# Attention and two MLP stages: two products for the row of maxima, last output tile and keys at 64, ScalarE's order and the token numbers' sends changed

## The edit

`max_row` has two products where it had four: the maxima of tiles 0 and 2 are put in rows MROW (96), those of tiles 1 and 3 in row BLK (64), and that of tile 4 in row BLK / 2 (32), so ScalarE copies the row in three instructions where it had two. ScalarE does this copy before the high part of q, not between those of q and k. The scores' piece of the keys of tile 4 is computed for 64 keys, not 128 (for heads from 3 on), and the outputs' products of that tile contract over 64 keys. The first of the three products of output tile 2 is put in front of the maxima of tile 3. The load of v stands ahead of the copies of the parts in SyncE's program. GpSimd sends the token numbers of the first group in two groups of five (at heads 21 and 24), where it sent two at each of five heads from 23 on; those of the second group stay.

```diff
--- before.py
+++ after.py
@@ -155,7 +155,9 @@
         v_tr = [sb(att, f"v_tr{i}", [P, SP_], F32) for i in range(2)]
         gates = sb(att, "gates", [P, DC, WN], F32)
         gate_raw = sb(att, "gate_raw", [P, DC, G2], F32)
-        negmax = [sb(att, f"negmax{i}", [P, FULL, MROW + 2], F32R) for i in range(2)]
+
+        negmax = [sb(att, f"negmax{i}", [P, 2, MROW + 2], F32R) for i in range(2)]
+        MAX_AT = [(0, MROW), (0, BLK), (1, MROW), (1, BLK), (0, BLK // 2)]
         ident_r = sb(att, "ident_r", [P, P], F32R)
         rsum = sb(att, "rsum", [P, 2, NT], F32)
         head_lg = sb(att, "head_lg", [P, NT, G2], F32)
@@ -374,7 +376,9 @@
         HOT_AT = (30, 31)
 
         IN_FRONT = 2
-        SEND_AT = [STEP_AT[0][8] + 4, STEP_AT[0][8] + 4 + NT]
+
+        SEND_AT = {STEP_AT[0][8] + 2: range(NT), STEP_AT[0][8] + 5: range(NT, NK)}
+        SEND_FROM = STEP_AT[1][8] + 1
 
         FIRST_AT = (5, 6, 7, 9)
 
@@ -537,16 +541,16 @@
                                  ).then_inc(noise_loaded[b], 16)
 
             for h in range(2, BH):
+                pair = h // 2
+                if h >= 6 and h % 2 == 0:
+                    load_v(pair - 1)
                 copy_parts(h)
-                pair = h // 2
                 if h == 3:
                     load_v(1)
                 if h % 2 == 0:
                     if pair + 1 < PAIRS:
                         load_qk(pair + 1)
                         load_vt(pair + 1)
-                    if h >= 6:
-                        load_v(pair - 1)
                 elif h >= 7:
                     store_x(pair - 3)
                 if h % H == 7:
@@ -757,16 +761,18 @@
 
             for h in range(4, BH):
                 low_parts(h)
-                for b, at in enumerate(SEND_AT):
-                    if at <= h < at + NT:
-                        send(b, (2 * (h - at), 2 * (h - at) + 1))
+                if h in SEND_AT:
+                    send(0, SEND_AT[h])
+                if h >= SEND_FROM:
+                    send(1, (2 * (h - SEND_FROM), 2 * (h - SEND_FROM) + 1))
                 if h >= 6 and h % 3 == 0 and (h - 6) // 3 < WPE:
                     split((h - 6) // 3)
-                for b, at in enumerate(SEND_AT):
-                    if at <= h < min(at + NT, BH - 1):
-
-                        pool.wait_ge(tokens_sent, 16 * NK * b + 32 * (h - at + 1))
-            send(1, range(2 * (BH - SEND_AT[1]), NK))
+
+                if h in SEND_AT:
+                    pool.wait_ge(tokens_sent, 16 * SEND_AT[h][-1] + 16)
+                if SEND_FROM <= h < BH - 1:
+                    pool.wait_ge(tokens_sent, 16 * NK + 32 * (h - SEND_FROM + 1))
+            send(1, range(2 * (BH - SEND_FROM), NK))
 
             def gather(cols, j, known=N):
 
@@ -879,8 +885,12 @@
 
                 r = h % RING
                 act.wait_ge(row_out, h + 1)
-                a.activation(q_aux[MROW:MROW + 1, r, 0:512], bank[MROW:MROW + 1, ROW_BANK, :], ACT.Copy)
-                a.activation(q_aux[MROW:MROW + 1, r, 512:S], bank[BLK:BLK + 1, ROW_BANK, 0:BLK], ACT.Copy
+
+                row = q_aux[MROW:MROW + 1, r, 0:FULL * P].rearrange("p (n i q) -> p n i q", n=2, i=2)
+                for i, at in enumerate((MROW, BLK)):
+                    a.activation(row[:, :, i, :], bank[at:at + 1, ROW_BANK, 0:2 * P].rearrange("p (n q) -> p n q", n=2),
+                                 ACT.Copy)
+                a.activation(q_aux[MROW:MROW + 1, r, FULL * P:S], bank[BLK // 2:BLK // 2 + 1, ROW_BANK, 0:BLK], ACT.Copy
                              ).then_inc(row_placed, 1)
 
             def exps(h):
@@ -920,10 +930,9 @@
                     act.wait_ge(ident_made, 1)
                     a.activation(ident_r[:], ident[:], ACT.Copy).then_inc(ident_ready, 1)
             for h in range(3, BH + 3):
+                max_row(h - 3)
                 if h < BH:
                     high_q(h)
-                max_row(h - 3)
-                if h < BH:
                     high_k(h)
                 exps(h - 3)
                 if h in SOFTPLUS_AT:
@@ -1125,8 +1134,8 @@
                 dve.wait_ge(max_ready, 4 * h + n + 1)
                 if n == 0 and h >= 2:
                     dve.wait_ge(row_out, h - 1)
-                at = (t, MROW) if t < FULL else (0, BLK)
-                d.reduce_max(negmax[h % 2][:, at[0], at[1]:at[1] + 1], max_view(t), AX.X, negate=True).then_inc(max_done, 1)
+                n, at = MAX_AT[t]
+                d.reduce_max(negmax[h % 2][:, n, at:at + 1], max_view(t), AX.X, negate=True).then_inc(max_done, 1)
 
             def v_gates(pair):
 
@@ -1626,8 +1635,8 @@
                     pe.wait_ge(row_placed, h)
                 else:
                     pe.wait_ge(ident_ready, 1)
-                for t in range(FULL):
-                    last = t_.matmul(bank[0:MROW + 2, ROW_BANK, t * P:(t + 1) * P], negmax[h % 2][:, t, :],
+                for n in range(2):
+                    last = t_.matmul(bank[0:MROW + 2, ROW_BANK, n * P:(n + 1) * P], negmax[h % 2][:, n, :],
                                      ident_r[:], start=True, stop=True)
                 last.then_inc(row_out, 1)
 
@@ -1646,13 +1655,15 @@
                         pe.wait_ge(exp_done, 4 * h + n - 2)
                     for c, q0, q1 in ST_PIECES[n]:
                         at = ex_at(c, q0)
-                        view, keys = st_view(h, n, at, at + q1 - q0), slice(c * P, (c + 1) * P)
+
+                        m = P if c < FULL or h < 3 else BLK
+                        view, keys = st_view(h, n, at, at + q1 - q0)[0:m], slice(c * P, c * P + m)
                         t_.matmul(view, k_hl[:, r, keys], q_lh[:, r, q0:q1], start=True, stop=False)
                         last = t_.matmul(view, k_aux[0:MROW + 1, r, keys], q_aux[0:MROW + 1, r, q0:q1],
                                          start=False, stop=True)
                     last.then_inc(st_ready, 1)
 
-            def outputs(h, tiles):
+            def outputs(h, tiles, part=None):
 
                 pair, i = h // 2, h % 2
                 for t in tiles:
@@ -1664,10 +1675,10 @@
                         if h >= 2:
                             pe.wait_ge(o_done, h - 1)
                     pe.wait_ge(exp_done, 4 * h + (1, 2, 3, 4, 4)[t])
-                    for c in range(t + 1):
-                        at, v_at = ex_at(c, t * P), (i * NT + c) * ON
-                        last = t_.matmul(bank[:, O_BANK + i, t * ON:t * ON + WN], ex[h % 2][:, at:at + P],
-                                         v_all[pair % 2][:, v_at:v_at + WN], start=c == 0, stop=c == t)
+                    for c in range(*part or (0, t + 1)):
+                        at, v_at, keys = ex_at(c, t * P), (i * NT + c) * ON, P if c < FULL else BLK
+                        last = t_.matmul(bank[:, O_BANK + i, t * ON:t * ON + WN], ex[h % 2][0:keys, at:at + P],
+                                         v_all[pair % 2][0:keys, v_at:v_at + WN], start=c == 0, stop=c == t)
                 if t == FULL:
                     last.then_inc(pv_ready, 1)
 
@@ -1680,10 +1691,11 @@
                     max_row(h + 1)
                 if out_:
                     outputs(h, (0, 1))
+                    outputs(h, (2,), (0, 1))
                 if more:
                     maxima(h + 2, (3,))
                 if out_:
-                    outputs(h, (2,))
+                    outputs(h, (2,), (1, 3))
                 if now:
                     scores(h + 1, (0,))
                 if h == BH - 2:
```

## The program it belongs to

```python
# q, k, v: (4, 8, 576, 64)
scores = scale * np.matmul(q, k.transpose(0, 1, 3, 2))
mask = block_i >= block_j                       # blocks of 64 tokens
scores = np.where(mask, scores, -1000000000.0)
scores = scores - np.max(scores, axis=-1, keepdims=True)
attn = np.exp(scores)
attn = attn / (np.sum(attn, axis=-1, keepdims=True) + 1e-09)
x = np.matmul(attn, v)                          # then (2304, 512)
# mixture of experts: top 2 of x @ w_gate + log1p(exp(x @ w_noise)) * noise
# out[token] += weight * (relu(x[token] @ w1[e]) @ w2[e])
# dense: h = x @ w_in; g = h * clip(h + 3, 0, 6) / 6; out = g @ w_out
```

## Baseline

| | before |
|---|---|
| median of 3 runs | 1139.55 us |
| the profiled execution's own time | 1140.0 us |
| its span in the profile | 1138.2 us |
| TensorE (PE) busy | 1115.3 us, 98% of the span |
| VectorE (DVE) busy | 500.1 us, 44% |
| ScalarE (ACT) busy | 408.9 us, 36% |
| GpSimd (POOL) busy | 252.7 us, 22% |
| chain that ended last | PE 96%, DVE 3%, ACT 1% |
| product for the row of maxima (L1630) | 128 instructions, first at 13.2 us, last at 237.3 us; 98 columns of weights, 128 moving |
| PE in the first 385 us, waiting for DVE's maxima | 4.5 us in 4 places, 1.8 us the longest |
| PE in the first 385 us, waiting for GpSimd or for a load of v | none listed |
| granted TensorE clock | 1.00 in every stretch asked for |

### One profiled run, no edit

How to read it: one execution, slowest core, us unless ns; L and a number is a source line. 1 busy time by engine, 2 the same in 40 slices (tenths; PEclk the granted TensorE clock), 3 DMA queues, 4 the chain that set the end, 5 groups by cost and what they waited for, 6 DMA issues and landing times.

```text
span 1138.2 us, 18246 instructions
## 1 busy us (share of the span) xinstructions
PE 1115.3 (98%) x6632; PEld 1025.8 (90%) x6633; DVE 500.1 (44%) x1038; ACT 408.9 (36%) x762; POOL 252.7 (22%) x326
## 2 busy tenths in 40 slices
PE   5999999999999999999999999999999999999998
PEld 5999999999889898989998999899999999999997
DVE  6556565768334343434343433544333333333222
ACT  5555555534223332323332333333223222222222
POOL 8566567721110101010101012510010100100000
PEclk9999999999999999999999999999999999999999
DMA  8888777534534343534343735511101110100000
GB/s 191 208 230 191 186 167 165 125 119 147 175 131 167 113 174 104 174 111 166 120 166 120 164 123 150 204 55 38 48 19 47 38 47 18 37 28 0 28 1 28
DMA packets 88703, 128.62 MB, mean 113 GB/s; under 512 B 33532, under 2 KB 43004, under 8 KB 88640
## 3 DMA queue, kind: packets, MB, share of 16 engines
q1 hardware_dynamic: 76128, 96.06, 29.5%
q0 software_dynamic: 7280, 21.77, 6.5%
q10 hardware_dynamic: 5232, 9.96, 3.0%
HBM read 87.52 MB, written 31.06 MB: 104 GB/s over the span
## 4 chain that ended last, share of the span: by engine, by line
PE 96%; DVE 3%; ACT 1%; issue 1%; DVEq 0%; ACTq 0%
PE bank L1551 25%; PE bank L1553 24%; PE bank L1552 24%; PE bank L1669 9%; PE bank L1585 3%; PE bank L1651 2%; PE bank L1650 2%; PE bank L1715 2%; PE bank L1598 2%; PE bank L1630 1%; PE bank L1847 1%; DVE negmax L1129 1%; PE bank L1618 0%; DVE k_aux L1089 0%; ACT xth L933 0%
## 5 line engine op out<-in xcount | busy, mean ns | idle before, releaser
L1522 DVE SCALAR_TENSOR_TENSOR gg<-tt,bank 128x384 f32<-128x384 f32 x96 | 53.2, 554 | 198.6 <-ACT tt L1059 198.6
L1059 ACT ACTIVATE tt<-bank 128x384 f32<-128x384 f32 x96 | 47.2, 492 | 229.1 <-PE bank L1553 227.5
L1669 PE MATMUL bank<-v_aug,ex 128*128 128x128 f32 x960 | 129.3, 277 | 0.0
L1669 PEld LDWEIGHTS bank<-v_aug,ex 128*128 128x128 f32 x960 | 121.8, 192 | 2.3
L1129 DVE TENSOR_REDUCE negmax<-bank 128x1 fp32r<-128x576 f32 (+4 forms) x160 | 83.5, 540 | 82.3 <-PE bank L1585 79.5
L773 POOL DMA_INDIRECT xg<-x_rows,idx x37 | 35.2, 952 | 321.7 <-DVE xtl L1392 313.1
L892 ACT ACTIVATE ex<-bank 128x448 f32<-128x448 f32 (+2 forms) x128 | 61.0, 502 | 84.9 <-PE bank L1651 84.9
L1398 DVE SCALAR_TENSOR_TENSOR ht1l<-bank,ht1h 128x384 fp32r<-128x384 f32 (+1 forms) x64 | 31.4, 490 | 119.5 <-ACT ht1h L937 119.4
L1398 DVE SCALAR_TENSOR_TENSOR ht0l<-bank,ht0h 128x384 fp32r<-128x384 f32 (+1 forms) x64 | 31.4, 490 | 111.9 <-ACT ht0h L937 109.7
L937 ACT ACTIVATE ht1h<-bank 128x384 fp32r<-128x384 f32 (+1 forms) x64 | 28.0, 438 | 145.5 <-PE bank L1553 145.5
L1551 PE MATMUL bank<-xth,wa 128*128 128x256 f32 (+1 forms) x252 | 78.2, 310 | 1.6 <-issue 1.1
(11 more groups left out here) (234 smaller groups left out, 2918.1 us busy)
## 6 DMA issues: line engine op xcount, KB each, us to landing
stage<-in_moe_w SPq DMA_DIRECT2D x64, 512.0 KB, 3.9
y_slots<-gb SPq DMA_DIRECT2D x42, 256.0 KB, 3.8
k_raw<-in_k_t SPq DMA_DIRECT2D x30, 288.0 KB, 5.2
y_slots<-ybuf ACTq DMA_DIRECT2D x15, 512.0 KB, 3.6
v_tr<-in_v_t SPq DMA_DIRECT2D x16, 288.0 KB, 5.2
q_raw<-in_q_t SPq DMA_DIRECT2D x15, 288.0 KB, 4.1
k_aux<-k_hl SPq DMA_DIRECT2D x30, 144.0 KB, 2.9
q_lh<-q_aux SPq DMA_DIRECT2D x30, 144.0 KB, 3.4
```

The costliest lines, as they stand in the source:

```text
L1059: a.activation(tt[:], bank[:, 3 + f % 4, 0:T2], ACT.Relu, bias=0.5, scale=1.0 / 6.0).then_inc(relu_ready, 1)
L1522: d.scalar_tensor_tensor(out=gg[f % 2][:], in0=tt[:], scalar=1.0, in1=bank[:, 3 + f % 4, 0:T2], op0=ALU.min, op1=ALU.mult).then_inc(g_read ...
L1669: last = t_.matmul(bank[:, O_BANK + i, t * ON:t * ON + WN], ex[h % 2][:, at:at + P], v_all[pair % 2][:, v_at:v_at + WN], start=c == 0, sto ...
```

## A guess before measuring

TensorE was taken as the limit, busy 79.91 of 80 us in mid-attention. Savings of 6.4 and 1.5 us, together 7.9, less 1 us taken off, gave 1139.55 - 7.9 + 1.0 = 1132.7 us, range 1130.6 to 1136.6 us.

## On the chip

The kernel needs nearly the same time, 0.14% more.

The changed kernel takes 1140.64 us, the median of 22 runs (1140.08 to 1141.29); before takes 1138.92 us, also over 22 runs (1138.05 to 1140.58). The ratio is 1.0014, with a 95% interval of 1.0009 to 1.0020: slightly slower, by 1.7 us, where 6.9 us less was forecast. The profiled execution took 1140.36 us, its span is 1138.3 us.

A forecast was written before the change was run, and what follows sets the result against it.

The forecast's parts named there:

- the outputs' product of the fifth key tile over 64 rows: Attention outputs on TensorE: loads and moves as many columns as before, so it changes the time by nothing.
- The row of maxima: TensorE's maxima row in each of 32 heads: two fewer products at 0.10 us each, 6.4 us less.
- The scores' piece for 64 keys: Scores on TensorE in 29 heads: about 0.025 us less for each of two products, 1.5 us less.
- 1 us taken off for the start and for VectorE's heads: Gain cut by 1 us for heads where VectorE's routing ends last and the start, where TensorE is not full.
- VectorE's first reduction: Ends just when TensorE wants its bank; the moved output product fills the 0.2 us left, so no wait.
- ScalarE's row: ScalarE's three copies of the maxima take about 0.2 us more, but end before TensorE wants them: no wait.
- the loads of v and the sends: v's load order and token-number sends: off the path, since TensorE waited for neither before.
- the strongest way to a slower kernel: ScalarE's later exponentials make TensorE wait 0.35 us in 29 heads: 10 us lost, 1142.8 us; chance of slower overall 0.03.

## Afterwards

### Why the forecast of a gain failed

The forecast was 1132.7 us, 6.9 us less than before. The measured time is 1140.64 us, 1.7 us more than before's 1138.92 us.

**The main cause: the outputs' product of the fifth key tile over 64 rows costs 11.1 us.** The forecast put this term at nothing, because the product loads and moves as many columns as before. That step failed. A turn, below, is the time from the start of one head's row of maxima on TensorE to the start of the next head's; turns with the products for the gates are about 1.1 us longer than plain ones. With this product alone put back to 128 rows, the changed kernel falls from 1140.64 to 1129.59 us; and with this product alone taken into the kernel of before, 1138.63 us become 1149.81 us. The trace shows how. The load of 64 rows is no slower (184 ns against 192 ns for 128 rows, from these two groups of the changed kernel's weight loads from 45 to 240 us; the columns are count, then busy us and mean ns, then idle before them):

```profile
L1680 PEld LDWEIGHTS bank<-v_aug,ex 128*128 128x128 f32 x759 | 97.6, 192 | 2.6
...
L1680 PEld LDWEIGHTS bank<-v_aug,ex 64*128 64x128 f32 x54 | 7.9, 184 | 3.3
```

But it is not started behind the product in front of it. It starts 0.32 us after the last load of 128 rows, where the pace is 0.11 us, and the next load of 96 rows again starts 0.30 us after it. That is 0.21 + 0.19 us beyond the pace in each of 32 heads; the plain turn is 0.38 us shorter without them (6.58 against 6.20 us). Over 96 rows instead of 64 the gaps vanish and the kernel takes 1128.79 us, so the cause is neither a row count that differs from its neighbours' nor the reading of a part of the rows. Whether it is 64 rows exactly, or any count up to some number below 96, was not tried.

The Trainium skill, on its page "TensorEngine Tiling (Array Packing)", in "Key Properties", says that changing the tiling mode, and not just the tile, drains TensorE; and under "Performance Considerations" it puts a contraction of 64 in the mode of two row tiles. By that rule, products of 128, 98, 97 and 96 rows share a mode and one of 64 does not: the traces agree, with 0.11 us between loads among the former and 0.30 to 0.32 us at each change to or from 64. The same section puts 64 columns of weights in a mode of two column tiles; read the same way, the scores' pieces for 64 keys would change the mode too, and here the trace does not agree, for no such gap stands beside them (below). The page "TensorE: Matmul & The Clock Gate" of the Trainium skill, in its step on LDWEIGHTS, says that a load's time follows its columns and not its rows. The 184 ns and 192 ns agree.

Only the gap and its dependence on the rows were measured. That the array empties is the page's word for it; no row here shows the array itself.

**The row of maxima, forecast at 6.4 us less, came out near that, but not by itself.** Its four loads took 0.40 us up to the next group's load, the two take 0.21 us: 0.19 us a head, 6.1 us in all. With only the 64-row product and the 64-key scores put back, the plain turn is 6.21 us where before had 6.44 us. But the shorter row shortens nothing in its own stretch. From the load of the maxima in front of the row to the load of the maxima behind it is 1.39 us in both kernels, and in both the second load starts 0.05 to 0.06 us after VectorE's reduction ends. What became shorter is the stretch after that, up to the scores' first load: 0.90 us before, 0.67 us now. Two loads of an output product have moved from there into the room that the row left. Kernel before, then changed kernel (timeline):

```profile
157.35 0.30 PEld L1585 LDWEIGHTS bank<-k_aux,q_aux 96*128 96x128 f32 x2
...
157.93 0.76 DVE L1129 TENSOR_REDUCE negmax<-bank 128x1 fp32r<-128x576 f32 x1 [1.41 <-PE bank L1585]
...
158.74 0.19 PEld L1585 LDWEIGHTS bank<-k_aux,q_aux 96*128 96x128 f32 x1
...
159.64 0.19 PEld L1650 LDWEIGHTS bank<-q_lh,k_hl 128*128 128x128 f32 x1
```

```profile
157.79 0.30 PEld L1594 LDWEIGHTS bank<-k_aux,q_aux 96*128 96x128 f32 x2
...
158.36 0.76 DVE L1138 TENSOR_REDUCE negmax<-bank 128x1 fp32r<-128x576 f32 x1 [1.79 <-PE bank L1594]
...
159.18 0.19 PEld L1594 LDWEIGHTS bank<-k_aux,q_aux 96*128 96x128 f32 x1
...
159.85 0.19 PEld L1661 LDWEIGHTS bank<-q_lh,k_hl 128*128 128x128 f32 x1
```

These rows suggest that the shorter row alone would have ended in a wait for VectorE; that kernel was not run.

**The scores' piece for 64 keys, forecast at 1.5 us less, was too large.** With the outputs over 128 rows, putting it back to 128 keys cost 0.2 us in time (1129.77 against 1129.59 us, not resolved) and 0.01 to 0.05 us a turn, about 1 us at most. Its 64 are columns of the weights, not rows, and no gap stands beside it: its loads start at 152.44 and 152.62 us and the next group at 152.68 us. Before, with 128 columns, the first two starts were 0.18 us apart as well, and the next group came 0.11 us later instead of 0.06 us (timeline):

```profile
202.37 0.19 PEld L1650 LDWEIGHTS bank<-q_lh,k_hl 128*128 128x128 f32 x1
202.55 0.19 PEld L1651 LDWEIGHTS bank<-q_aux,k_aux 97*128 97x128 f32 x1
202.66 0.30 PEld L1585 LDWEIGHTS bank<-k_aux,q_aux 96*128 96x128 f32 x2
```

So one of the two steps is 0.05 us shorter, where the forecast took 0.025 us off each, and the turn shows only a part of it.

**1 us taken off for the start and for VectorE's heads was wrong in sign.** Those two places gained. With the outputs over 128 rows the second row of maxima starts at 22.09 us, against 23.39 us before, and the turn that took 7.59 us before, at 200 us, takes 6.19 us. Without the 64-row product the change is worth 9.0 us (1138.63 to 1129.59 us), where the forecast made it 6.9 us. The gain in that one turn is luck of timing: in the kernel of before with the 64-row product alone the wait is gone too (that turn takes 6.83 us, the plain turn of that kernel). What starts the second row earlier was not found; ScalarE's order is not it (22.10 us with the old one).

**No wait was expected after VectorE's first reduction, at ScalarE's row, or at the loads of v and the sends.** In the ordinary turns the profile lists none. The reduction ends at 151.43 us and the load of the next maxima starts at 151.48 us, so there is no room left there; the row is placed 0.35 us before TensorE wants it; the first exponential starts at 153.11 us, 0.96 us after the scores' first load, where before it was 0.84 us, and no turn grew by it. With the outputs over 128 rows, ScalarE's old order gives 1129.95 us and the new one 1129.59 us. The route that the forecast named as the strongest way to a slower kernel, exponentials that start later because ScalarE makes both high parts behind the row, was thus not the one that came; the kernel became slower by another. What the load of v and the grouped sends are worth by themselves was not run.

The two profiled executions differ by 0.36 us, and the last row of maxima starts 0.35 us later after the change, so the attention has all of that. The medians differ by 1.7 us: the profiled execution of before, at 1140.0 us, was 1.1 us above its median, that of the changed kernel 0.3 us below its own, and where in them that lies was not found.

### What to carry to other kernels

A smaller contraction on TensorE is not a smaller cost: price the change to it and back from it, by the distance between the starts of weight loads, before and behind. Where operands above the needed rows are zero anyway, keep the full rows (or 96): the loads of 64 rows were 0.11 us apart like those of 128, so no run here shows a saving that would pay for two changes of 0.2 us. When work is taken out in front of a wait, move other work into its place. When an engine is full and gets through fewer instructions in the same time, look at the spacing of its loads, since busy time as modelled covers such gaps.

### What the runs showed of the hardware

- A product over 64 rows between products over 128 and 96 rows costs 0.40 us beyond its pace (0.38 us of a plain turn); over 96 rows it costs nothing extra. Narrowing a load to 64 columns has no such price, and little gain: the load takes 137 ns where 128 columns take 190 ns, and the turn is 0.01 to 0.05 us shorter.
- Two small VectorE operations were about four times longer while GpSimd was at work on the low parts. In the same traces VectorE's operations that read a bank were not longer then (its reductions of 576 columns took 0.76 us with GpSimd busy or idle). In the kernel before, near 204 us, with GpSimd in a subtraction (timeline):

```profile
204.59 1.59 POOL L721 TENSOR_TENSOR k_hl<-k_raw,k_hl 64x288 fp32r<-64x288 f32 x2
...
204.66 0.81 DVE L1182 TENSOR_TENSOR lg<-sp,nz 128x40 f32<-128x40 f32 x1
...
205.51 0.72 DVE L1183 TENSOR_TENSOR lg<-lg,logits 128x40 f32<-128x40 f32 x1
```

In the changed kernel the same two steps, in a stretch in which GpSimd had been idle for 6.71 us, waiting for the addresses (timeline):

```profile
205.13 0.20 DVE L1191 TENSOR_TENSOR lg<-sp,nz 128x40 f32<-128x40 f32 x1
...
205.35 0.20 DVE L1192 TENSOR_TENSOR lg<-lg,logits 128x40 f32<-128x40 f32 x1
...
205.99 1.00 POOL L758 DMA_INDIRECT token_at<-token_id,address  x1 [6.71 <-DVE address L1242]
```

This is where the turn at 200 us lost its wait of 0.91 us for VectorE. The sends in groups are not needed for it. In the kernel of before with the 64-row product alone, which has the sends of before, the same two steps fell behind GpSimd's subtraction, and they were as short (timeline):

```profile
213.69 0.19 DVE L1182 TENSOR_TENSOR lg<-sp,nz 128x40 f32<-128x40 f32 x1
...
213.91 0.20 DVE L1183 TENSOR_TENSOR lg<-lg,logits 128x40 f32<-128x40 f32 x1
...
214.55 1.00 POOL L754 DMA_INDIRECT token_at<-token_id,address  x1 [2.63 <-DVE address L1233]
```

The 64-row product is the only edit there, so a TensorE slower by 0.4 us a turn was enough to move the two steps away from the subtraction. What the grouped sends do by themselves was not run.
